# Weighing the values of a finished head in the slots of the next head, with the values as stationary operand in two column groups

**Trace summary.** How to read it: one execution, slowest core, us unless ns; L and a number is a source line. 1 busy time by engine, 2 the same in 40 slices (tenths; PEclk the granted TensorE clock), 3 DMA queues, 4 the chain that set the end, 5 groups by cost and what they waited for, 6 DMA issues and landing times.

```text
span 565.9 us, 8762 instructions
## 1 busy us (share of the span) xinstructions
PE 506.3 (89%) x3378; PEld 411.0 (73%) x3378; DVE 312.7 (55%) x500; ACT 303.1 (54%) x449; POOL 126.9 (22%) x83
## 2 busy tenths in 40 slices
PE   4599999999999999999996776677698889998996
PEld 3489999999999999999993222123387668886874
DVE  4244555545555454555535311016999897888850
ACT  2367667676666767666655100002744775676650
POOL 3130303003030210300000000005333455454641
PEclk9999999999999999999999796789999999999999
DMA  8897373596645972371009499992000020001001
GB/s 195 183 189 165 68 171 64 111 344 146 151 85 129 329 159 67 76 199 67 1 10 395 190 379 393 377 378 107 1 2 0 0 75 0 1 0 74 0 0 74
DMA packets 49333, 75.76 MB, mean 134 GB/s; under 512 B 24752, under 2 KB 27696, under 8 KB 48688
## 3 DMA queue, kind: packets, MB, share of 16 engines
q1 hardware_dynamic: 48792, 73.85, 44.2%
q10 hardware_dynamic: 504, 1.39, 1.1%
HBM read 51.45 MB, written 3.15 MB: 96 GB/s over the span
## 4 chain that ended last, share of the span: by engine, by line
PE 76%; DMA 7%; DVE 7%; issue 3%; SPq 2%; ACT 2%; POOL 1%; DVEq 0%; POOLq 0%
PE o_acc L288 32%; PE unit L288 30%; PE unit L894 11%; DMA w<-in_moe_w 6%; DVE fu L795 2%; DVE g L806 1%; PE o_acc L860 1%; DVE fe L790 1%; SPq L325 1%; PE unit L950 1%; POOL g_lo L506 1%; ACT fe L612 1%; DMA turned<-in_q 1%; DMA vn<-in_v 1%; DVE fv L798 1%
## 5 line engine op out<-in xcount | busy, mean ns | idle before, releaser
L675 DVE TENSOR_REDUCE nmax<-unit 128x1 f32<-128x768 f32 x96 | 91.9, 957 | 123.5 <-PE unit L288 123.5
L541 ACT ACTIVATE probs<-unit,shift,keep 128x768 f32<-128x768 f32 x96 | 95.3, 993 | 94.1 <-DVE shift L678 94.1
L288 PEld LDWEIGHTS o_acc<-vn,turned 128*128 128x128 f32 x1152 | 136.5, 191 | 4.8 <-issue 0.5
L288 PE MATMUL o_acc<-vn,turned 128*128 128x64 f32 x1152 | 138.7, 270 | 0.3 <-DMA vn<-in_v 0.3
L288 PE MATMUL unit<-op 128*128 128x512 f32 (+1 forms) x384 | 93.1, 366 | 6.1 <-DMA op<-bit 6.1
L506 POOL TENSOR_TENSOR g_lo<-g,g_hi 128x1024 fp32r<-128x1024 f32 x24 | 73.0, 3040 | 88.3 <-ACT g_hi L619 88.3
L894 PE MATMUL unit<-ident,probs 128*128 128x128 f32 x576 | 80.6, 277 | 1.3 <-ACT probs L541 1.3
L549 ACT COPY turned<-unit 128x768 f32<-128x768 f32 x96 | 75.7, 788 | 1.3 <-PE unit L894 1.2
L288 PEld LDWEIGHTS unit<-op 128*128 128x128 f32 x384 | 60.2, 195 | 15.2 <-issue 10.8
L894 PEld LDWEIGHTS unit<-ident,probs 128*128 128x128 f32 x576 | 68.0, 152 | 1.9 <-issue 1.8
L288 PE MATMUL unit<-wo_hi,g_hi 128*128 128x512 f32 x96 | 38.9, 405 | 12.4 <-DVE m_pack L784 5.5
(11 more groups left out here) (120 smaller groups left out, 585.3 us busy)
## 6 DMA issues: line engine op xcount, KB each, us to landing
w<-in_moe_w SPq DMA_DIRECT2D x16, 2048.0 KB, 11.8
op<-cuts SPq DMA_DIRECT2D x31, 384.0 KB
op<-cuts SPq DMA_DIRECT2D x31, 192.0 KB
w_in_sb<-in_moe_w_in SPq DMA_DIRECT2D x1, 4096.0 KB, 19.6
wo_raw<-in_moe_w_out SPq DMA_DIRECT2D x2, 2048.0 KB, 17.0
vn<-in_v SPq DMA_DIRECT2D x8, 384.0 KB, 3.4
out_x<-stage SPq DMA_DIRECT2D x12, 256.0 KB, 2.4
qn<-in_q SPq DMA_DIRECT2D x14, 192.0 KB, 4.3
```

Of the source, the lines that this page charges most:

```text
L288: return nc.tensor.matmul(out_, lhsT, rhs, start=start, stop=stop, skip_group_check=True)
L541: sc.activation(probs[i % 3][:, :], unit("S", i)[:, 0:S], ACT.Exp, bias=shift[:, g % 4, t:t + 1], scale=keep[:, g % 4, t:t + 1], accum_out ...
L675: ve.tensor_reduce(nm, unit("S", i)[:, 0:S], AX.X, ALU.max, negate=True).then_inc(max_done, 1)
```

**Timings so far.**

| | us |
|---|---|
| median of 3 runs | 570.3 (566.44 to 573.83) |
| profiled execution | 567.69 |
| its span in the trace | 565.9 |
| PE busy | 506.3 (89%) |
| PE weight loads busy | 411.0 (73%) |
| DVE busy | 312.7 (55%) |
| ACT busy | 303.1 (54%) |
| POOL busy | 126.9 (22%) |
| DMA, mean rate | 134 GB/s |

**Computes.**

```
# attention: q, k, v (2, 8, 768, 64), proj (64, 6)
q_bucket = sum over 6 bits of 2**bit * (q @ proj > 0);  k_bucket likewise
scores = q @ k.T / 8, and -1e9 where q_bucket != k_bucket
attn = softmax(scores);  out = attn @ v
# x = out as (1536, 512); soft mixture of 8 experts, 4 slots each
logits = x @ phi;  d = softmax(logits, over tokens);  c = softmax(logits, over slots)
slot_out[e] = relu((d.T @ x)[e] @ w1[e]) @ w2[e];  x = c @ slot_out
# feed forward, 512 -> 2048 -> 512
h = x @ w_in;  out = (h * tanh(log1p(exp(h)))) @ w_out
```

**Patch.**

- **W with its operands swapped.** `weigh(g, k)` takes one block k of 128 keys for all six query tiles of head g. The values (128 keys x 64) are the stationary operand, and the turned exponentials stream: 384 columns (three tiles of queries) for each of two products. The first writes partitions 0 to 63 of the bank, column group 0 to 63 of the array, the second, for the last three tiles, partitions 64 to 127. The sum over k runs over six calls. As all six tiles must be turned first, head h - 1 is weighed in the slots of head h, and the last head after the last slot.
- `turned` becomes two buffers of a whole head; ACT's copy writes its six blocks of 128 columns into it at a stride.
- **The result must be turned back**, as it stands with the head dimension on the partitions. ACT copies it to `ot` (`copy_out`, slot 0 of the head after next), PE turns it with three turnings (`turn_out`, slot 1, the new side piece "F"), and DVE divides (`norm`, in slot 1, now ahead of the row maximum).
- **Side pieces** use the bank of head h, as that is now the free one.
- **Places.** To make room, q and k have one regular place instead of two (only pair 1 has another, in memory that expert weights use later). `load_qk(n)` waits until pair n - 1 is turned. `load_v(n)` waits for whole heads. `load_w1(2)` waits until the last two spreads have landed.

```diff
--- before.py
+++ after.py
@@ -57,8 +57,11 @@
+
     def side_piece(h, s):
         pair = h // 2 + 1 if h % 2 == 0 else (h + 3) // 2
+        if s == 1 and h >= 2:
+            return "F", h - 2
         if pair >= NP or s < 2:
             return None
         if h % 2 == 1:
@@ -109,23 +112,29 @@
         e_at = [top[0] - 4 * C * F2]
         att_at = top[0]
-        qn = [sb(f"qn{n}", [P, T, 2, D]) for n in range(2)]
-        kn = [sb(f"kn{n}", [P, T, 2, D]) for n in range(2)]
+
+        W1, SLOT = 4 * C * F, 4 * (C * F + FC * DM)
+        ring_at = (nc.sbuf_usable_end - 2 * SLOT) // 32 * 32
+        early_at = [ring_at]
+
+        rows_const = sb("rows_const", [P, 4, S], at=early_at)
+        qn = [sb(f"qn{n}", [P, T, 2, D], at=early_at if n else None) for n in range(2)]
+        kn = [sb(f"kn{n}", [P, T, 2, D], at=early_at if n else None) for n in range(2)]
         qk_t = sb("qk_t", [P, 2, S])
+
+        cuts = sb("cuts", [P, 4, S], F32R)
         QA, QB, KA, KB = range(4)
         PLACES = 3
         op = [sb(f"op{n}", [P, 4, S], F32R, at=e_at if n < 2 else None) for n in range(PLACES)]
-
-        cuts = sb("cuts", [P, 4, S], F32R)
         bit = sb("bit", [P, HS], F32R)
         vn = [sb(f"vn{n}", [P, 2, T, D]) for n in range(2)]
         probs = [sb(f"probs{n}", [P, S], at=e_at if n < 2 else None) for n in range(3)]
-        turned = [sb(f"turned{n}", [P, T, P]) for n in range(3)]
-
-        first_qk = [t[:, :, :].rearrange("p k q -> p (k q)").rearrange("p (h t d) -> p h t d", h=2, t=T)
-                    for t in turned[0:2]]
+        turned = [sb(f"turned{n}", [P, T, S]) for n in range(2)]
+
+        first_qk = [t[:, 0, :].rearrange("p (h t d) -> p h t d", h=2, t=T) for t in turned]
+        ot = sb("ot", [P, HS])
         hash_w = sb("hash_w", [P, 32])
         nmax = sb("nmax", [P, 4, T])
         keep = sb("keep", [P, 4, T])
...
...
@@ -253,7 +258,14 @@
             return qk_t[:, (i - 4) % 4 // 2, HS * (i % 2):HS * (i % 2) + HS]
         def rest_bank(h):
-            return o_bank(h + 1)
+            return o_bank(h)
+
+
+        def qk_place(n):
+            return 1 if n == 1 else 0
+
+        def qk_loads(n):
+            return 1 if n == 1 else n - 1
         def ops_of(g):
@@ -334,16 +346,16 @@
         @block.sync
         def _(sp):
             def load_qk(n):
-                b = n % 2
+                b = qk_place(n)
                 if n >= 2:
-                    sp.wait_ge(t_done, t_pieces(n - 2, 1))
+                    sp.wait_ge(t_done, t_pieces(n - 1 if n > 2 else 0, 1))
                 for h in range(2):
                     sp.dma_start(qn[b][:, :, h, :], q_h[:, 2 * n + h, :, :]).then_inc(qk_in[b], 16)
                     sp.dma_start(kn[b][:, :, h, :], k_h[:, 2 * n + h, :, :]).then_inc(qk_in[b], 16)
             def load_v(n):
                 if n >= 2:
-                    sp.wait_ge(pv_done, 6 * (2 * (n - 2) + 2))
+                    sp.wait_ge(pv_done, 2 * (n - 2) + 2)
                 sp.dma_start(vn[n % 2][:, :, :, :], v_h[:, 2 * n:2 * n + 2, :, :]).then_inc(v_in[n % 2], 16)
             def spread(g):
@@ -397,6 +409,9 @@
                     load_w1(1)
                     load_w2(1)
+            for g in (G - 2, G - 1):
+                done, count = ops_of(g)
+                sp.wait_ge(done, count)
             load_w1(2)
             sp.wait_ge(normed, G)
@@ -543,10 +558,19 @@
             def copy_probs(i):
+                g, t = i // T, i % T
                 act.wait_ge(p_turned, i + 1)
-                if i >= 3:
-                    act.wait_ge(pv_done, i - 2)
-                sc.copy(turned[i % 3][:, :, :].rearrange("p k q -> p (k q)"), unit("P", i)[:, 0:S]).then_inc(p_by_act, 1)
+                if g >= 2:
+                    act.wait_ge(pv_done, g - 1)
+                sc.copy(turned[g % 2][:, :, t * P:(t + 1) * P], unit("P", i)[:, 0:S].rearrange("p (k q) -> p k q", q=P)
+                        ).then_inc(p_by_act, 1)
+
+            def copy_out(g):
+
+                act.wait_ge(pv_done, g + 1)
+                if g >= 1:
+                    act.wait_ge(o_turned, g)
+                sc.copy(ot[:, :], o_bank(g)[:, 0:HS]).then_inc(o_copied, 1)
             act.dma_start(first_qk[1], k_h[:, 0:2, :, :]).then_inc(k_in, 16)
             act.wait_ge(k_in, 16)
@@ -564,12 +588,16 @@
                 exponentials(i)
             for h, s in SLOTS:
                 i = T * h + s
+                if s == 0 and h >= 2:
+                    copy_out(h - 2)
                 copy_probs(i)
                 piece = side_piece(h, s)
                 if piece and piece[0] == "T":
                     copy_turned_half(h, piece[1])
                 if i + LEAD < T * G:
                     exponentials(i + LEAD)
+            copy_out(G - 2)
+            copy_out(G - 1)
             for n in range(0, NT, 2):
                 act.wait_ge(x_transposed, n + 1)
@@ -685,10 +713,12 @@
                 if g >= 1:
                     dve.wait_ge(normed, g)
                 ve.reciprocal(rden[:, :], den[:, :]).then_inc(rden_done, 1)
-                dve.wait_ge(pv_done, T * (g + 1))
+                dve.wait_ge(o_turned, g + 1)
                 dve.wait_ge(rden_done, g + 1)
-                ve.tensor_tensor(x_cols(g), o_bank(g)[:, 0:T * D].rearrange("p (t d) -> p t d", t=T),
-                                 rden[:, :].unsqueeze(2).broadcast_to([P, T, D]), ALU.mult).then_inc(normed, 1)
+                ve.tensor_tensor(x_cols(g).rearrange("p (e t) d -> p e t d", e=2),
+                                 o_bank(g)[:, 0:T * D].rearrange("p (t e d) -> p e t d", t=3, e=2),
+                                 rden[:, :].rearrange("p (e t) -> p e t", e=2).unsqueeze(3).broadcast_to([P, 2, 3, D]),
+                                 ALU.mult).then_inc(normed, 1)
             for cols in (slice(QB, KB + 1, 2), slice(QA, KA + 1, 2)):
                 ins = ve.memset(rows_const[64:96, cols, :], 0.0)
@@ -705,10 +735,11 @@
                 piece = side_piece(h, s)
                 if piece and piece[0] == "H":
                     bits(piece[1], rest_bank(h))
+                if piece and piece[0] == "F":
+                    norm(piece[1])
                 if T * h + s + LEAD < T * G:
                     row_max(T * h + s + LEAD)
-                if s == 0 and h > 0:
-                    norm(h - 1)
+            norm(G - 2)
             norm(G - 1)
             link(ve.tensor_reduce(sel4[:, :], ident[:, :].rearrange("p (g s) -> p s g", g=4), AX.X, ALU.add))
@@ -840,8 +871,8 @@
                 if n == 0:
                     pe.wait_ge(q_paired if x == 0 else k_paired, 1)
                 else:
-                    pe.wait_ge(qk_in[n % 2], 64 * ((n + 1) // 2))
-                src = (qn, kn)[x][n % 2]
+                    pe.wait_ge(qk_in[qk_place(n)], 64 * qk_loads(n))
+                src = (qn, kn)[x][qk_place(n)]
                 for t in range(T):
                     ins = nc.tensor.transpose(u[:, t * P:(t + 1) * P], src[:, t, :, :].rearrange("p h d -> p (h d)"),
                                               ident[:, :])
@@ -851,11 +882,12 @@
                 n, part = 2 + (i - 4) // 4, (i - 4) % 4
                 if part == 0:
-                    pe.wait_ge(normed, h)
-                    pe.wait_ge(qk_in[n % 2], 64 * ((n + 1) // 2))
+                    if h >= 2:
+                        pe.wait_ge(normed, h - 1)
+                    pe.wait_ge(qk_in[qk_place(n)], 64 * qk_loads(n))
                 else:
                     pe.wait_ge(t_copied, i)
-                src = (qn, kn)[part // 2][n % 2]
+                src = (qn, kn)[part // 2][qk_place(n)]
                 for t in range(3):
                     ins = nc.tensor.transpose(rest_bank(h)[:, t * P:(t + 1) * P],
                                               src[:, 3 * (part % 2) + t, :, :].rearrange("p h d -> p (h d)"), ident[:, :])
@@ -894,24 +926,33 @@
                     ins = nc.tensor.transpose(u[:, f], probs[i % 3][:, f], ident[:, :])
                 ins.then_inc(p_turned, 1)
-            def weigh(i):
-
-                g, t = i // T, i % T
-                pe.wait_ge(p_by_act, i + 1)
-                if t == 0 and g >= 2:
-                    pe.wait_ge(normed, g - 1)
-
-                for piece in [side_piece(g - 1, s) for s in range(T) if t == 0 and g >= 1]:
-                    if piece and piece[0] == "T":
-                        pe.wait_ge(t_copied, piece[1] + 1)
-                    if piece and piece[0] == "H":
-                        pe.wait_ge(bits_done, piece[1] + 1)
-                if t == 0 and g % 2 == 0:
-                    pe.wait_ge(v_in[g // 2 % 2], 16 * (g // 4 + 1))
-                for k in range(T):
-                    ins = mm(o_bank(g)[:, D * t:D * t + D], turned[i % 3][:, k, :], vn[g // 2 % 2][:, g % 2, k, :],
-                             k == 0, k == T - 1)
-                ins.then_inc(pv_done, 1)
+            def weigh(g, k):
+
+                if k == 0:
```

(46 more changed lines are left out.)

**Predicted.** PE was taken to bound the attention stage. W -25.5, turning back +4.5, head 0 -3.8, the end +4.3 sum to -20.5 us: 567.7 profiled becomes 547.2, by the median 549.8; forecast 548, range 535 to 566.

**Effect.** Change in run time: -4.8%.

The changed kernel takes 542.1 us (median of 4 runs, 542.0 to 542.4), the kernel before 570.3 on the same chip (566.4 to 573.8): a ratio of 0.952, 95% interval 0.947 to 0.958. The forecast was 548, with a range of 535 to 566. The profiled execution has a span of 540.3 us against 565.9, 25.6 less.

The account below looks back on a forecast made before the run.

Parts of the forecast that it names:

- PE bounds, and W goes at the pace of its loads: Attention stage: PE has no gap; W's 12 instructions take 1.28 us, 0.107 each, the pace of 128-column weight loads.
- Two groups of 64 overlap: New W: its two products run side by side in two column groups, as the hash block's four groups of 32 do.
- serial: Rival in W: groups of 64 run one after the other, W = 1.66 us, kernel 610 us; chance 0.05.
- chained rival: Rival in W: program order makes three steps of the passes, W = 1.34 us, kernel 578 us; chance 0.05.
- unhidden loads: Rival in W: weight loads show on the second pass, W = 1.10 us, kernel 558 us; chance 0.04.
- the rule weighed: Trainium skill's rule for PE: a weight load overlaps running matmuls only in a different row group, so each pass shows its load.
- W = 0.99: New W per slot, priced like the hash block: 0.67 us for two passes, 0.32 for entering and leaving the split array.
- 25.5: 88 slots from tile 6 to tile 94, each 0.29 us shorter through the new W: 25.5 us saved.
- Turning back: Slot 1 of heads 2 to 15: three turnings on PE, 14 x 0.32 = 4.5 us added, ACT's copy hidden.
- Head 0: Its slots lose W and PE outruns its suppliers: 18.3 us becomes about 14.5, 3.8 saved (0 to 6.4).
- The end: After the last P: 3.2 us becomes 7.7, with the last head's six W in one run; 4.3 added (3.5 to 5.5).
- Nothing for SP's queue, ACT's order and the norm: Later q, k and v loads, ACT's order (0.86 us slack for exponentials) and DVE's norm in slot 1 cost nothing.

Follow-up runs that it names:

- one_group: The changed kernel with both products of W in the same 64-column group of the array: 603.0 us, ratio 1.060 to the kernel before.
- w_two: The changed kernel with two blocks of keys weighed together in slots 1, 3 and 5: 532.8 us, ratio 0.935 to the kernel before.
- no_turn_back: The changed kernel without ACT's copy of the result and without its turnings: 534.6 us, ratio 0.942 to the kernel before.
- late_loads: The kernel before with only the changed q and k places, their waits and the third expert load's wait: 567.9 us, ratio 1.001.
- w_three: The changed kernel with three blocks of keys weighed together in slots 2 and 5: 563.9 us, ratio 0.992 to the kernel before.
- two_den: w_two with VectorE's sums-plus-epsilon and reciprocal moved to slot 2 of the head before: 531.8 us, ratio 0.935 to the kernel before.
- copies_den: two_den with ScalarE's two copies put ahead of the two exponentials: 530.2 us, ratio 0.932 to the kernel before.

**Why the prediction was right, and where it was off.**

- *PE bounds, and W goes at the pace of its loads*: right. *Two groups of 64 overlap*: right (one_group, and the paired starts). The serial and the chained rival are out. So are unhidden loads, and with them the rule weighed: one_group puts a pass at 0.32 us, no more than the 0.34 priced from the earlier trace rows, though each pass there has its own load.
- *W = 0.99*: the term that was mis-sized. Two heads lost 34.08 - 30.57 = 3.51 us, and 0.67 were added, so twelve W saved 4.18, 0.348 each: W costs 0.93. The mechanism held and this size was 0.06 off. By one_group and w_two a pass is 0.32, so W is 0.64 of passes and 0.29 of entering and leaving the split array (0.31 by w_two's sum), where the hash block has 0.35. The hash block was the nearest row, but it stands behind P and ahead of S, and W behind S and ahead of P. By the starts entering costs 0.18 behind P (0.76 - 0.58) and 0.08 behind S (0.87 - 0.79). By the chain entering costs about the same, and leaving costs 0.21 ahead of S (0.91 - 0.70) and 0.15 ahead of P. The place is what differs in both; which side it is stays open.
- From P of tile 6 to P of tile 94 the forecast was 25.5 - 4.5 = 21.0 us less. Before: 289.07 (P of tile 94 in its timeline) - 42.24 = 246.83. After: 259.28 - 38.40 = 220.88, 25.95 less. The 0.058 that W was priced too dear makes 5.1 us over 88 slots, which is the difference.
- *Turning back*: 0.32 a head forecast, 0.335 measured (no_turn_back), with the copy free. Right.
- *Head 0*: P of tile 0 to tile 6, 18.3 us before, forecast 14.5, measured 38.40 - 23.82 = 14.58. Right, and for the reason given: PE waits for exponentials in it. That it came so close has some luck: slots 2 to 5 were set at 2.0 to 2.5 us each, and took 1.68 to 2.72.

```profile
23.82 1.51 PE L926 MATMUL unit<-ident,probs 128*128 128x128 f32 x6 [1.29 <-ACT probs L556]
...
34.26 0.85 PE L926 MATMUL unit<-ident,probs 128*128 128x128 f32 x6 [1.22 <-ACT probs L556]
...
38.40 0.84 PE L926 MATMUL unit<-ident,probs 128*128 128x128 f32 x6 [0.90 <-ACT probs L556]
```

- *The end*: P of tile 94 to the end of the division, 295.08 - 289.07 = 6.0 us before, 269.64 - 259.28 = 10.4 after: 4.4 added, forecast 4.3. Six W in a run took 4.04, twelve steps of 0.337 with the edges.
- *Nothing for SP's queue, ACT's order and the norm*: right for this kernel. The loads were shown alone (late_loads). ACT's slack was real and smaller than the 0.86 us forecast for the exponentials: in the plain slot above ACT ends with the exponential at 256.37 and its P starts at 256.98, 0.61 us later. w_two used it up and w_three overran it. The norm was right by its place: the hold that VectorE suffers beside POOL was overlooked, and costs nothing only as long as it falls elsewhere.
- *Sum*: -20.5 forecast, -25.6 in the spans, -28.2 in the medians. The spans add up from the parts: 25.95 in the slots, 3.7 in head 0, 4.4 lost at the end, and 0.3 outside them. So the 5.1 us beyond the forecast are W's. The other 2.6 of the medians come with the spread of the kernel before, whose runs lie 7 us apart; when both ran again the medians were 26.4 apart. The last norm ended at 269.6 us and not near 275, by the same 5 us.

**What to carry to other kernels.**

When a small moving operand makes PE wait for its weight loads, swap the operands and fill the array with column groups, but price the entry and the exit (0.31 us together here) and put split work side by side. A neighbouring block of the same form in the trace is a good price; look at what stands ahead of it and behind it there. Before making PE's work uneven, follow one tile from scores to P, on every engine. Weighing two blocks at a time won 1.10 us of two heads (w_two); with the small VectorE operations out of POOL's way it won 1.36 (two_den), and with the copies ahead of the exponentials as well 1.79 (copies_den).

**What was not expected.**

- A VectorE addition of 128 x 6 elements took 0.16 us alone and up to 1.54 beside POOL's subtractions of 128 x 768. The row maxima out of PSUM (0.96) and the operations on 128 x 1 (0.15 and 0.20) kept their times in the same stretch.
- Groups of 32 columns followed at once by groups of 64 save only one passage: the chain has 1.58 us for both together, and 0.78 and 0.80 for them apart.
